# Gate, output and expert stages of a float32 transformer layer: other positions for one ScalarE copy and for three kinds of VectorE low parts

**Profile.** How to read it: one execution, slowest core, us unless ns; L and a number is a source line. 1 busy time by engine, 2 the same in 40 slices (tenths; PEclk the granted TensorE clock), 3 DMA queues, 4 the chain that set the end, 5 groups by cost and what they waited for, 6 DMA issues and landing times.

```text
span 1398.5 us, 21385 instructions
## 1 busy us (share of the span) xinstructions
PE 1365.4 (98%) x7736; PEld 1254.5 (90%) x7736; DVE 870.6 (62%) x1381; ACT 706.6 (51%) x1376; POOL 415.4 (30%) x576
## 2 busy tenths in 40 slices
PE   7998989999999999999999999999999999999999
PEld 5877778999989898989999898989899999989897
DVE  6997985885555373668854554646678646455362
ACT  6887886663444242546644433425366445343241
POOL 4576775541022120214510121212044202112100
PEclk9999999999999999999999999999999999999999
DMA  4547631223144221222321643122223313122302
GB/s 95 142 135 160 152 101 57 80 82 92 43 123 105 76 70 52 92 75 76 91 76 31 151 91 91 47 75 76 91 62 91 91 31 106 39 82 61 91 8 83
DMA packets 190217, 117.84 MB, mean 84 GB/s; under 512 B 63872, under 2 KB 168352, under 8 KB 190112
## 3 DMA queue, kind: packets, MB, share of 16 engines
q1 hardware_dynamic: 187120, 111.41, 27.7%
q0 software_dynamic: 1792, 4.76, 2.1%
q10 hardware_dynamic: 1200, 0.30, 0.1%
HBM read 102.27 MB, written 14.16 MB: 83 GB/s over the span
## 4 chain that ended last, share of the span: by engine, by line
PE 92%; DVE 4%; ACT 2%; issue 1%; POOL 1%; DMA 0%; SPq 0%; DVEq 0%; ACTq 0%; POOLq 0%
PE pb L1050 28%; PE pb L1052 27%; PE pb L1051 27%; PE ov L502 2%; PE pt L476 2%; PE st L447 2%; DVE pzl L379 1%; PE ov L499 1%; DVE nmax L361 1%; ACT probs L283 1%; PE ov L518 1%; PE st L462 1%; ACT pzh L299 0%; POOL probs L248 0%; ACT gate L903 0%
## 5 line engine op out<-in xcount | busy, mean ns | idle before, releaser
L1050 PE MATMUL pb<-xch,ul 128*128 128x384 f32 x1176 | 397.6, 338 | 2.1 <-ACT u2b L883 1.2
L1052 PE MATMUL pb<-xch,uh 128*128 128x384 f32 x1176 | 393.3, 334 | 0.0
L1051 PE MATMUL pb<-xcl,uh 128*128 128x384 f32 x1176 | 393.2, 334 | 0.0
L830 POOL TENSOR_TENSOR us<-ura 128x256 f32<-128x256 f32 x84 | 62.9, 749 | 846.6 <-DVE ul L763 838.6
L1050 PEld LDWEIGHTS pb<-xch,ul 128*128 128x128 f32 x1176 | 220.7, 188 | 15.7 <-issue 8.7
L1052 PE MATMUL pb<-ch,rh 128*128 128x512 f32 x576 | 224.6, 390 | 0.0
L1051 PE MATMUL pb<-cl,rh 128*128 128x512 f32 x576 | 224.5, 390 | 0.0
L1050 PE MATMUL pb<-ch,rl 128*128 128x512 f32 x576 | 224.0, 389 | 0.0
L1051 PEld LDWEIGHTS pb<-xcl,uh 128*128 128x128 f32 x1176 | 220.9, 188 | 0.4
L1052 PEld LDWEIGHTS pb<-xch,uh 128*128 128x128 f32 x1176 | 220.7, 188 | 0.0
L942 DVE TENSOR_TENSOR cl<-craw,ch 128x512 fp32r<-128x512 f32 x132 | 92.6, 711 | 107.8 <-ACT ch L877 107.1
(11 more groups left out here) (124 smaller groups left out, 2310.1 us busy)
## 6 DMA issues: line engine op xcount, KB each, us to landing
ura<-in_moe_w_dram SPq DMA_DIRECT2D x96, 256.0 KB, 3.1
craw<-in_moe_w_dram SPq DMA_DIRECT2D x96, 256.0 KB, 2.8
x1d<-halves SPq DMA_DIRECT2D x32, 288.0 KB, 2.5
ura<-in_moe_w_gate_dram SPq DMA_DIRECT2D x36, 256.0 KB, 3.2
ura<-in_moe_w_val_dram SPq DMA_DIRECT2D x36, 256.0 KB, 3.2
craw<-in_moe_w_out_dram SPq DMA_DIRECT2D x36, 256.0 KB, 2.8
out_dram<-mixed SPq DMA_DIRECT2D x18, 256.0 KB, 2.1
qn<-in_q_dram SPq DMA_DIRECT2D x32, 128.0 KB, 2.7
```

The costliest lines, as they stand in the source:

```text
L830: nc.gpsimd.tensor_tensor(us[:, 0, :], a21, a22, ALU.add).then_inc(us_ok, 1)
L1050: nc.tensor.matmul(acc, lhs[1], rhs[0], start=start, stop=False, skip_group_check=True)
L1051: nc.tensor.matmul(acc, lhs[0], rhs[1], start=False, stop=False, skip_group_check=True)
L1052: return nc.tensor.matmul(acc, lhs[0], rhs[0], start=False, stop=stop, skip_group_check=True)
```

**Starting point.**

| what | before |
|---|---|
| median of three runs | 1399.5 us |
| span of the profiled execution | 1398.5 us |
| PE busy (share of the span) | 1365.4 us (98%) |
| DVE busy | 870.6 us (62%) |
| ACT busy | 706.6 us (51%) |
| POOL busy | 415.4 us (30%) |
| PE's share of the chain that ended last | 92% |
| PE busy between 350 and 410 us | 59.98 of 60.00 us |
| PE busy between 620 and 710 us | 89.58 of 90.00 us |
| granted TensorE clock, each stretch from 300 us on | 1.00 |

**Computes.**

```python
# attention: q, k, v of (4, 8, 576, 64); block-causal mask of 64 x 64 blocks
scores = where(mask, q @ k.T / sqrt(64), -1e9)
x = softmax(scores) @ v                       # as (2304 tokens, 512)
# gated stage: w_gate, w_val (512, 1536), w_out (1536, 512)
x = (sigmoid(x @ w_gate) * (x @ w_val)) @ w_out
# expert stage: four experts, w1 (4, 512, 1024), w2 (4, 1024, 512)
p = domain_probs / (domain_probs.sum(-1, keepdims=True) + 1e-9)
out = 0
for e in range(4):
    out += p[:, e:e+1] * (maximum(x @ w1[e], 0) @ w2[e])
```

**Patch.** On ScalarE the copy u2b of a unit stands ahead of `hidden_hi` of the value unit before it. On VectorE the low part of the first output piece moves ahead of c11 of the last value unit; of each expert's first two down pieces, the low part of one moves behind c22 in the fourth unit, and of the other behind the last c22. In `x_dve_rest` the third sum of token blocks moves behind the first low part. The work itself is the same.

```diff
--- before.py
+++ after.py
@@ -720,9 +720,10 @@
             lo_t1(dve, f, c)
 
         def x_dve_rest(dve, f, c):
-            for i in range(3):
-                sum_t(f, c, i)
+            sum_t(f, c, 0)
+            sum_t(f, c, 1)
             lo_t(dve, f, c, 0)
+            sum_t(f, c, 2)
             lo_b22(dve, f, c)
             lo_t(dve, f, c, 1)
             lo_t(dve, f, c, 2)
@@ -924,9 +925,9 @@
                 c21(n - 1)
             if more:
                 hi_4(act, n + 1)
+            copy_of(n, "a", u2b, 6, c12_ok, u2_ok)
             if before and kind(n - 1) == "val":
                 hidden_hi(n - 1)
-            copy_of(n, "a", u2b, 6, c12_ok, u2_ok)
             if before:
                 rest(n - 1)
 
@@ -1015,11 +1016,13 @@
                     c_buffer(n)[:, 0:3, :].rearrange("p a n -> p (a n)"),
                     rh[:, up % UUNITS, 0:3, :].rearrange("p a n -> p (a n)"), rr_lo)
 
-        def dve_unit(n):
+        def dve_unit(n, behind_c22=None, ahead_of_c11=None):
             before = not first_of_phase(n)
             more = before and n + 1 < UNITS * SUPERS
             if before:
                 c22(n - 1)
+                if behind_c22 is not None:
+                    lo_piece(behind_c22)
                 if kind(n - 1) == "gate" and n % UNITS >= 2:
                     hidden_lo_4(n - 2)
                 if kind(n - 1) == "val":
@@ -1035,6 +1038,8 @@
                 lo_4(dve, n + 1)
             if before and kind(n - 1) == "val":
                 hidden_lo_123(n - 1)
+            if ahead_of_c11 is not None:
+                lo_piece(ahead_of_c11)
             c11(n)
             c12(n)
             if before and kind(n - 1) == "up":
@@ -1443,8 +1448,7 @@
             for s in range(SUPERS):
                 n0, c0 = UNITS * s, PIECES * s
                 for j in range(0 if s else 2, 2 * GUNITS):
-                    dve_unit(n0 + j)
-                lo_piece(c0)
+                    dve_unit(n0 + j, ahead_of_c11=c0 if j == 2 * GUNITS - 1 else None)
                 c22(n0 + 2 * GUNITS - 1)
                 gated_rest(n0 + 2 * GUNITS - 1)
                 gated_21(n0 + 2 * GUNITS - 1)
@@ -1468,10 +1472,10 @@
                 for e in range(E):
                     last = n0 + 2 * GUNITS + UUNITS * e + UUNITS - 1
                     for g in range(UUNITS):
-                        dve_unit(n0 + 2 * GUNITS + UUNITS * e + g)
-                        if g >= UUNITS - 2:
-                            lo_piece(c0 + OUTS + EF * e + g - UUNITS + 2)
+                        dve_unit(n0 + 2 * GUNITS + UUNITS * e + g,
+                                 behind_c22=c0 + OUTS + EF * e if g == UUNITS - 1 else None)
                     c22(last)
+                    lo_piece(c0 + OUTS + EF * e + 1)
                     r21(last)
                     r_rest(last)
                     for f in range(EF):
```

**Outcome.** The edit hardly moved the run time (-0.41%).

The kernel after the change took 1394.95 us (median of four runs, 1392.78 to 1395.54), against 1399.33 us for the kernel before in the same comparison (1398.49 to 1400.76): a ratio of 0.9959 with a 95% interval of 0.9945 to 0.9973. It is faster by 4.4 us, 0.4%.

What follows compares the result with a forecast made beforehand. TensorE was taken to bound the kernel behind the attention stage, so time moves only where its weight loads stand idle. Sum: 1399.5 - 4.7 - 2.1 - 2.4 + 2.1 = 1392.4 us, between 1389.5 and 1397.0.

Steps and rivals of the forecast that it cites:

- c22 no longer behind a weight piece's low part: Twelve experts' passes, fourth unit and down product: "issue" waits are for c22; moving it ahead gains 24 x 0.2 = 4.7 us.
- The first output piece: Its low part holds TensorE 2.2 us in three passes; inside VectorE's wait for the gate it holds nothing: 2.1 us gained.
- The copy u2b ahead of the split of the hidden blocks: Fifteen gate units following a value unit: copy on time, split and c22 later; 0.16 us net each, 2.4 us gained.
- The third sum of blocks behind a low part: Start of a pass's expert stage: late sum delays ScalarE's third split, s1 copy and product 6; 2.1 us lost, three passes.

**Why the prediction was right, and where it was off.**

The forecast was 1392.4 us, between 1389.5 and 1397.0, and faster; the kernel took 1394.95 us, 4.4 us less than before.

**The main cause: c22 no longer behind a weight piece's low part.** In each expert of the kernel before VectorE did two down pieces' low parts (0.6 us of its time each) ahead of c22, the sum that product 4 waits for, and TensorE's loads for product 4 stood 0.24 and 0.36 us. The profile calls these waits "issue", as if nothing had caused them; the forecast took them for waits for c22, since a load starts 0.11 to 0.12 us behind c22's end each time. With this part of the change alone all 24 waits were gone, an expert's period fell from 62.26 to 61.89 us, and the kernel took 1395.23 us against 1400.11 us. Twelve periods give 12 x 0.37 = 4.4 us, and the whole stretch from the first sigmoid copy to the last mix fell by 4.6 us in that kernel, since one expert's period had been 62.43 us before. The forecast had 4.7 us; its product, 24 x 0.2, is 4.8, a slip of 0.1 us that changes nothing.

**The first output piece: as forecast.** Its low part was put into VectorE's wait for the gate, and the three waits of 0.7 us are gone. The distance from the last sigmoid copy to the first output copy fell by 0.7 us (16.3 to 15.6 us) in each of three passes, 2.1 us, as forecast. It stayed at 16.3 us with the change in the experts' pieces alone, rose to 16.43 us with the ScalarE copy alone, and stayed at 15.60 us with all of the change but the order of the sums; so the gain is this part's by elimination. This part was not run by itself.

**The copy u2b ahead of the split of the hidden blocks: right sign, a mis-sized term and half a mechanism.** u2b is the partial sum that product 7 waits for, and the split is ScalarE's high part of the hidden blocks. The forecast was 0.16 us net for each pair of units, 2.4 us in all. Measured were 14.83 to 14.70 us per pair in the second pass, 0.12 us (74.13 to 73.52 us over five pairs), and over the fifteen pairs of the three passes 0.48 + 0.61 + 0.58 = 1.7 us. The forecast said that c22 would follow the later split, unless GpSimd hides it. It was hidden wholly: behind VectorE's product of the last block with its gate (L987, after the change L988), the split starts at 0.87 us instead of 0.59 us, but c22 at 4.85 us instead of 4.86 us. The rest is that TensorE, no longer held at product 7, now arrives earlier at a product 4 whose c22 comes when it always came. The forecast had read that product 4 had only about 0.1 us to spare, but counted this against the delay of the split alone; it also caps what the earlier arrival can gain, and 0.12 us was to be had. The rows that show it, from the kernel before, timelines of POOL and of DVE:

```profile
651.77 0.74 POOL L835 TENSOR_TENSOR us<-us,ura 128x256 f32<-128x256 f32 x1
652.59 1.73 POOL L838 TENSOR_TENSOR us<-ura,us 128x256 f32<-128x256 f32 x1
```

```profile
649.93 0.55 DVE L987 TENSOR_TENSOR cb<-pb,gate 128x384 f32<-128x384 f32 x1
...
652.04 1.68 DVE L992 TENSOR_TENSOR hl<-cb,hh 128x1152 fp32r<-128x1152 f32 x1 [0.83 <-ACT hh L913]
...
654.79 0.55 DVE L973 TENSOR_TENSOR cb<-pb,s5b 128x384 f32<-128x384 f32 x1
```

After the change:

```profile
651.16 0.73 POOL L836 TENSOR_TENSOR us<-us,ura 128x256 f32<-128x256 f32 x1
651.97 1.74 POOL L839 TENSOR_TENSOR us<-ura,us 128x256 f32<-128x256 f32 x1
```

```profile
649.33 0.55 DVE L988 TENSOR_TENSOR cb<-pb,gate 128x384 f32<-128x384 f32 x1
...
651.72 1.39 DVE L993 TENSOR_TENSOR hl<-cb,hh 128x1152 fp32r<-128x1152 f32 x1 [1.11 <-ACT hh L914]
...
654.18 0.55 DVE L974 TENSOR_TENSOR cb<-pb,s5b 128x384 f32<-128x384 f32 x1
```

Before, the low part began 0.27 us behind the start of GpSimd's third sum and took 1.68 us; after the change it began 0.56 us behind it and took 1.39 us. Either way it ended 1.95 us behind that start. At the end of a pass's gate stage, where GpSimd runs nothing beside it, the same low part took 1.36 us:

```profile
711.51 1.36 DVE L992 TENSOR_TENSOR hl<-cb,hh 128x1152 fp32r<-128x1152 f32 x1 [0.96 <-ACT hh L913]
```

GpSimd's fourth sum, which starts while the low part runs, took 1.73 us against 0.74 us where no such low part runs.

The Trainium skill's page "SBUF — State Buffer", section "Who interferes with whom", says that a VectorE instruction with two SBUF inputs contends with a GpSimd instruction that reads SBUF. The same page of the Trainium skill, section "SBUF: two separate sides", says that whichever of the two starts first has the port pair for the whole instruction and the other blocks. By that rule, the trace agrees in both directions: VectorE lost 0.3 us behind one GpSimd sum, and the next one lost 1.0 us behind VectorE. It does not quite agree on the whole instruction: after the change VectorE lost only about 0.03 us though GpSimd's recorded span had 0.17 us to go. The page "Perfetto Trace Analysis" of the Trainium skill, section "GPSIMD Engine Instruction", warns that the recorded span of a GpSimd instruction is unreliable, so the recorded end may be what is off.

**The third sum of blocks behind a low part: the loss as forecast.** Where a pass's expert stage starts, VectorE's third sum of token blocks was put behind a low part. That low part waits for ScalarE's split, so the sum comes late, and with it ScalarE's third split and the copy of the partial sum s1 behind it, for which product 6 waits. The distance from the last output copy to the first ReLU copy rose from 9.62 to 10.30 us, 2.0 us in three passes (forecast 2.1). With the three sums back in one row and the rest of the change kept, it fell to 9.62 us again and the kernel took 1392.34 us, where the whole change took 1394.95 us.

**Where the sum was off: the copy's term, and the attention stage put at nothing.** From the first sigmoid copy to the last mix the two traces show 1155.10 - 1148.69 = 6.4 us, and the terms measured in it are 4.6 + 2.1 + 1.7 - 2.0 = 6.4 us. The forecast of 7.1 us was 0.7 us too much for this stretch, all of it in the term of the copy (2.4 us forecast, 1.7 us measured). The other 2.0 us up to the 4.4 us of the medians lie where nothing was changed, which the sum took to stay as it was: from the start to the first sigmoid copy, most of it the attention stage, the profiled run of after took 238.38 us and that of before 236.72 us, 1.66 us more. The granted TensorE clock between 105 and 140 us was a mean of 0.85 there against 0.90 before, and 0.95 against 1.00 in the first 35 us. These are means over the two levels, 1.2 and 2.4 GHz. Of the six profiled executions the one with the shortest such stretch (235.65 us, the experts' pieces alone) had a mean below 1.00 in one 35 us window only (0.95), and the whole change, with the two lowered means just named, had the longest. From run to run the same kernel's time goes with this: three of the eight later runs of the kernel before had a mean clock of 0.999 and took 1398.15 to 1398.73 us, and one had 0.995 and took 1403.45 us. Three of the four runs of after had 0.995 or 0.996, and the fourth, with 0.998, took 1392.78 us. Compared at the same mean clock, single runs of after are 6.3 to 7.9 us below single runs of before (at 0.996, 1394.78 and 1395.12 us against 1401.46 us; at 0.995, 1395.54 us against 1403.45 us; at 0.998, 1392.78 us against 1400.62 us). That the difference of the medians, 4.4 us, is smaller than the 6.4 us of the stretch is therefore put down to the clock in the attention stage. This is an argument from a few runs, and no experiment set the clock; why it falls in one run more than in another is open. So of the 2.6 us between forecast and measurement 0.7 us are the copy's term, and the rest lies in a stretch to which the forecast gave no term.

**What to carry to other kernels.**

When TensorE is busy 98% of the time, look at idle time ahead of its weight loads and at the distance between starts of matmuls, not at its busy time, and do not believe the label "issue": look what ended 0.1 us earlier on another engine. In an engine's fixed order, put first what frees a bank or a buffer that the bottleneck waits for, and fill gaps with work that is needed later. But see what the moved instruction itself waits for: an early start for a low part that waits for ScalarE made everything behind it late. A gain at one wait goes only as far as the next late producer: the ScalarE copy moved alone shortened the gate stages by 1.75 us (0.49 + 0.63 + 0.63), but with the output piece left as late as before only 1.3 us of it arrived.

**What the runs showed of the hardware.**

- Between the end of the VectorE or ScalarE instruction that a weight load waited for and the start of the load lay 0.11 to 0.12 us at product 4 (c22 at 391.32, load at 391.44; c22 at 654.73, load at 654.85) and at product 6 (s1 copy at 759.08, load at 759.20), but only 0.05 us at product 7 (copy u2b at 652.38, load at 652.43). Why the two differ is open. From 300 us on, the label "issue" stood at product 4 alone.
- 0.24 us of idle time ahead of a load of a 384-column matmul cost 0.19 us between starts of matmuls, 0.36 us behind 512-column matmuls about 0.2 us, 0.29 us at product 7 about 0.24 us, and 0.19 us at product 4 0.14 us. In each of these the idle time of the load was more than the time that it cost.
- VectorE's subtraction of 128x1152 took 1.36 us alone, 1.39 us begun 0.56 us behind the start of a GpSimd sum, and 1.68 us begun 0.27 us behind one. An instruction that is released later need not end later.
